# Gated attention and two MLPs on one core: attention by blocks of 384 tokens over four pairs with kept states

### Which function is being tuned?

```
q, k, v, f_logit: (4, 8, 768, 48)          batch, head, token, feature
f = 1 / (1 + exp(-f_logit))
state = zeros(48, 48) per batch and head
for t in range(768):
    state = f[t][:, None] * state + outer(k[t], v[t])
    y[t]  = q[t] @ state
x  = y by token: (3072, 384)
x  = max(0.01 h, h) @ w_out,  h = x @ w_in          w_in (384, 2048), w_out (2048, 384)
logits = x @ w_gate (8 experts); every expert takes its 384 tokens, greedily by the largest logit
out[tokens of e] = max(x @ w1[e], 0) @ w2[e]        w1 (8, 384, 1024), w2 (8, 1024, 384)
```

### What was edited?

Attention now goes by blocks of 384 tokens. A block is three chunks, all four pairs have buffers of their own (`qk`, `vals`, `state`, `y_pair` with a pair index), and the state at the end of the first block of a batch is kept and carried into the second. Within a group of two pairs the steps alternate: step n is of one pair, n + 1 of the other, and the state that a step needs is of two steps earlier. Each step is cut into `score` (scores, turned keys) and `settle` (update, y), and `settle(n - 1)` follows `score(n)`.

The scores of the two heads are two matmuls of 48 rows by 128 columns, one on the lower and one on the upper half of the array's rows, into two banks; `q_apart` and its copies go. The turned keys (`ps_k`) and the update (`ps_u`) have a bank each, the gate rows and the joined rows share one.

Stage one is written out over 128 slots without a hardware loop. The opening is the attention of the first block (12 steps) and three steps of the second, with the 16 `turn_out` beside it, two to a step from step 5 on; their inputs come through three tiles of 384 columns that ACT reloads (13 transfers on ACT's queue). The other 81 steps lie in slots 0 to 94, 12 in 14 slots. POOL splits w_in in 16 pieces of 384 columns. A block's end in `down` and in the experts' second product raises its semaphore once for each of the three row tiles, and the copies wait for each in turn.

```diff
-STEPS = PAIRS * CH
+PACE = 14
+CB = BLK // P
+STEPS = PAIRS * CB
+ALL_STEPS = BATCHES * BLOCKS * STEPS
...
-        qk = sb("qk", [P, 2, 3, SEQ])
+        qk = sb("qk", [P, PAIRS, 3, BLK])
...
+        def opening():
+            for m in range(2):
+                yield "logs", m
+            for m in range(2):
+                yield "cumulate", m
+            for m in range(2):
+                yield "factors", m
+                yield "scale", m
+            for m in (2, 3):
+                yield "logs", m
...
+            for n in range(STEPS):
+                yield "score", n
+                if n > 0:
+                    yield from settle(n - 1)
+                for what in beside.get(n, ()):
+                    yield what
+                for f in range(max(2 * n - 10, 0), max(2 * n - 8, 0)):
+                    yield "turn_out", f
+            yield from settle(STEPS - 1)
+            yield "split", 0, 0
+            for n in range(STEPS, STEPS + 3):
+                yield "score", n
+                if n > STEPS:
+                    yield from settle(n - 1)
+                yield "turn_out", FT - 2 + n - STEPS
+            yield "cumulate", 6
+            yield "split", 0, 1
+            yield "factors", 6
+            yield "split", 0, 2
+            yield "logs", 7
+            yield "scale", 6
...
+            for slot in range(NB * FT):
+                t, j = divmod(slot, FT)
...
+                yield "up", t, j
...
+                for n in at.get(slot, ()):
+                    yield "score", n
+                    yield from settle(waiting)
+                    waiting = n
...
+            def score(n):
...
+                reached(pe, scores_masked, n)
+                for h in range(2):
+                    rows = slice(64 * h, 64 * h + HD)
+                    last = nc.tensor.matmul(ps_heads[:, h, 0:P], qk[rows, hp, 1, chunk], qk[rows, hp, 0, chunk],
+                                            start=True, stop=True)
+                last.then_inc(scores_done, 1)
+                if has_keys(n):
+                    kb = keys_before(n)
+                    reached(pe, k_rows_ready, kb)
+                    nc.tensor.transpose(key_area, qk[0:HP, hp, 1, chunk], ident[0:HP, 0:HP]).then_inc(k_turned, 1)
+            def settle_step(n):
...
+                if has_keys(n):
+                    kb = keys_before(n)
+                    pe.wait_ge(k_rows_ready, kb + 1)
+                    if kb >= 1:
+                        pe.wait_ge(*update_read[kb - 1])
...
+                    if f + WIN < FT:
+                        act.dma_start(out_tile[:, f % WIN, :], w_out[(f + WIN) * P:(f + WIN + 1) * P, :])\
+                            .then_inc(out_tile_in[f % WIN], 16)
...
-                if s == ST - 1:
+                if s == ST - 1 or j == FT - 1:
                     last.then_inc(down_done, 1)
```

More of the change, by code:

```diff
@@ L192, in gated_attention_two_mlps @@
[L192 to L197, removed]
+        acc_banks = [ps_gate[:], ps_heads[:, 1, :], ps_u[:]]
+        x2_banks = [[ps_heads[:, 0, :], ps_h[0][:], ps_h[1][:]], acc_banks]
+        turn_row_banks = [ps_heads[:, 0, :], ps_k[:], ps_y[:]]
+        y_area = ps_y[0:2 * HD, 0:P]
+        update_area = ps_u[0:HP, 0:2 * HD]
@@ L532, in _ @@
         def _(pool):
[L534 to L535 removed]
+            nc.gpsimd.memset(vals[:, :, :, HD:2 * HD], 0.0).then_inc(consts, 1)
             nc.gpsimd.memset(gate_out[:], 0.0).then_inc(gate_out_zeroed, 1)
@@ L697, in set_apart @@
-            def set_apart(ab, hp):
-                act.wait_ge(q_scaled, ab * PAIRS + hp + 1)
-                if isinstance(ab, int) and ab == 0 and hp == 0:
-                    act.wait_ge(apart_zeroed, 1)
-                reached(act, scores_done, ab * STEPS + hp * CH)
-                for h in range(2):
-                    rows = slice(64 * h, 64 * h + HD)
-                    nc.scalar.activation(q_apart[rows, h, :], qk[rows, hp % 2, 0, :], ACT.Copy)\
-                        .then_inc(q_apart_ready, 1)
@@ L846, in _ @@
-            nc.scalar.preload_act_table_set("natural_log_exp_and_others")
-            both(act, body)
+            nc.scalar.preload_act_table_set("natural_log_exp_and_others")
+            for what, *a in schedule():
+                if what == "logs":
+                    logs(*a)
+                elif what == "factors":
+                    factors(*a)
+                elif what == "score" and has_keys(*a):
+                    copy_keys(*a)
+                elif what == "settle":
+                    copy_y(*a)
+                elif what == "ship":
+                    ship(*a)
+                elif what == "split":
+                    split_x(*a)
+                elif what == "up":
+                    leak(*a)
+                elif what == "gate" and a[1] == FT // 4 - 1:
+                    gate_rows(a[0])
+                elif what == "turn_out":
+                    turn_out(*a)
+                elif what == "split_out":
+                    round_out(*a)
+                elif what == "split_g":
+                    round_g(*a)
@@ L1374, in _ @@
-            both(pe, body)
+            for what, *a in schedule():
+                if what == "score":
+                    score(*a)
+                elif what == "settle":
+                    settle_step(*a)
+                elif what == "up":
+                    up(*a)
+                elif what == "gate":
+                    gate(*a)
+                elif what == "join":
+                    join_rows(*a)
+                elif what == "turn_out":
+                    turn_out(*a)
             def down(n, s):
```

813 lines of the change are left out of this document (365 added, 448 removed).

### What does the profiler show before the change?

How to read it: one execution, slowest core, us unless ns; L and a number is a source line. 1 busy time by engine, 2 the same in 40 slices (tenths; PEclk the granted TensorE clock), 3 DMA queues, 4 the chain that set the end, 5 groups by cost and what they waited for, 6 DMA issues and landing times.

```text
span 992.7 us, 16779 instructions
## 1 busy us (share of the span) xinstructions
PE 884.6 (89%) x5901; PEld 803.8 (81%) x5901; DVE 496.8 (50%) x1159; ACT 383.9 (39%) x778; POOL 226.9 (23%) x209
## 2 busy tenths in 40 slices
PE   2689798988989788999999999999984999999994
PEld 2678677877777677888888888888884999999994
DVE  7663655445553655445477787777841222212210
ACT  3363544344442544334322333332221444444430
POOL 7400000010000000021100000000003577777741
PEclk9596999999999999999999999999987999999998
DMA  8463544442544344156435444343342345545520
GB/s 212 136 136 66 115 112 108 114 129 72 117 115 126 109 95 95 65 197 196 170 96 184 120 135 146 113 125 101 102 135 72 96 144 174 174 152 165 162 69 24
DMA packets 69637, 123.49 MB, mean 124 GB/s; under 512 B 30928, under 2 KB 42000, under 8 KB 69584
## 3 DMA queue, kind: packets, MB, share of 16 engines
q1 hardware_dynamic: 55760, 72.38, 28.5%
q0 software_dynamic: 11456, 45.69, 12.8%
q10 hardware_dynamic: 2368, 4.72, 2.3%
HBM read 83.37 MB, written 34.67 MB: 119 GB/s over the span
## 4 chain that ended last, share of the span: by engine, by line
PE 67%; DVE 13%; issue 7%; ACT 6%; DMA 4%; POOL 2%; ACTq 0%; DVEq 0%; POOLq 0%
PE ps_h L1311 11%; PE ps_h L1313 10%; PE ps_h L1312 10%; PE ps_acc L1311 6%; PE ps_acc L1313 6%; PE ps_acc L1312 6%; PE ps_s L1267 3%; PE ps_k L1413 2%; PE ps_y L1277 2%; PE ps_acc L1346 2%; DVE cum_rel L913 2%; DMA w_raw<-w_in 2%; DVE g_lo L986 2%; ACT w_raw L778 1%; ACT q_apart L705 1%
## 5 line engine op out<-in xcount | busy, mean ns | idle before, releaser
L1311 PE MATMUL ps_h<-x_hi,w_hi 128*128 128x384 f32 x576 | 206.9, 359 | 6.0 <-DVE w_raw L968 4.5
L1312 PE MATMUL ps_h<-x_lo,w_hi 128*128 128x384 f32 x576 | 195.9, 340 | 0.0
L1313 PE MATMUL ps_h<-x_hi,w_lo 128*128 128x384 f32 x576 | 195.7, 340 | 0.0
L968 DVE TENSOR_TENSOR w_raw<-ps_h,w_raw 128x384 f32<-128x384 f32 x128 | 71.3, 557 | 144.8 <-ACT w_raw L778 144.5
L811 ACT ACTIVATE g_hi<-qk 128x384 fp32r<-128x384 f32 x128 | 67.0, 524 | 176.4 <-PE ps_h L1313 95.9
L1311 PE MATMUL ps_acc<-w_hi,g_hi 128*128 128x384 f32 x384 | 134.2, 350 | 0.0
L1313 PE MATMUL ps_acc<-w_hi,g_lo 128*128 128x384 f32 x384 | 130.2, 339 | 0.0
L1312 PE MATMUL ps_acc<-w_lo,g_hi 128*128 128x384 f32 x384 | 130.1, 339 | 0.0
L580 POOL DMA_DIRECT2D g_kept<-w_raw x64 | 34.8, 543 | 392.7 <-DVE w_raw L968 385.4
L1311 PEld LDWEIGHTS ps_h<-x_hi,w_hi 128*128 128x128 f32 x576 | 109.1, 189 | 14.8 <-issue 7.9
L1312 PEld LDWEIGHTS ps_h<-x_lo,w_hi 128*128 128x128 f32 x576 | 109.4, 190 | 0.0
(11 more groups left out here) (188 smaller groups left out, 1457.0 us busy)
## 6 DMA issues: line engine op xcount, KB each, us to landing
g_kept<-w_raw POOLq DMA_DIRECT2D x64, 384.0 KB, 2.6
qk<-g_kept SPq DMA_DIRECT2D x64, 384.0 KB, 3.2
w_raw<-w SPq DMA_DIRECT2D x32, 768.0 KB, 4.5
qk<-qkf SPq DMA_DIRECT2D x32, 288.0 KB, 5.4
qk<-qkf SPq DMA_DIRECT2D x32, 144.0 KB, 5.5
vals<-v SPq DMA_DIRECT2D x32, 144.0 KB, 6.5
x_rows<-cum_rel POOLq DMA_DIRECT2D x24, 192.0 KB, 4.2
w_raw<-w_in POOLq DMA_DIRECT2D x4, 768.0 KB, 8.0
```

The costliest lines, as they stand in the source:

```text
L968: nc.vector.tensor_tensor(g_full[:, j % RING, :], ps_h[j % 2][:, 0:BLK], g_full[:, j % RING, :], ALU.max).then_inc(g_ready, 1)
L1311: nc.tensor.matmul(to, a_hi, b_hi, start=start, stop=False)
L1312: nc.tensor.matmul(to, a_hi, b_lo, start=False, stop=False)
L1313: last = nc.tensor.matmul(to, a_lo, b_hi, start=False, stop=stop)
```

### How fast was the old version?

| | us |
|---|---|
| median of 3 timed executions | 987.8 (987.66 to 987.97) |
| profiled execution, its own time | 994.37 |
| span in the trace of that execution | 992.7 |
| PE busy / PEld busy | 884.6 (89%) / 803.8 (81%) |
| DVE / ACT / POOL busy | 496.8 (50%) / 383.9 (39%) / 226.9 (23%) |
| chain that ended last: PE, DVE, issue, ACT, DMA | 67%, 13%, 7%, 6%, 4% |

### What did the forecast say?

TensorE, busy 89% of the span, was taken as the bound. First `up` at 73, stage one 357 and remainder 501.8 us sum to 931.8 us of span, 933.5 profiled, less 6.6: 927 us, range 897 to 963.

### What happened to the run time?

Faster: a run takes 3.8% less time than it did.

The changed kernel takes 949.6 us (median of 4 executions, 948.6 to 952.0) against 987.7 of the kernel before (985.7 to 988.0, timed beside it): ratio 0.962, 95% interval 0.960 to 0.965. The forecast was 927.0, its range 897 to 963. The direction was right and the range holds the time; the likeliest case (910 to 943) does not. The profiled execution took 948.87 us, its span is 947.1.

What follows compares the result with a forecast made beforehand.

Steps and rivals of the forecast that it cites:

- First scores: Start of the opening: scaled q and k of pair 0 ready sooner, first scores at 14.5 us instead of 18.1.
- Stage one: Slots with 81 attention steps of 1.40 us, most waits gone: 357 us instead of 391.6, bounds 332 and 375.
- Rivals 1 and 5: Stage one: steps keep part of their waits, 949 or 978 us, 20%; or DVE sets the slot, 996 us, 5%.
- Scores in halves: Attention scores as two matmuls on array halves: +0.05 us a step, between -0.23 and +0.30.
- Rival 3: Score halves free of a switch and the opening short: 897 us; chance 10%.
- rival 4: Score halves run one after the other, +0.30 us a step for +0.05: 947 us; chance 5%.
- The opening: From first scores to first `up`: steps, turn_outs, closing chain and 3 us for low clock; `up` at 73 us, bounds 56 and 86.
- rival 2: Opening stays at the lower clock because waits leave PE idle often: first `up` at 86, 940 us; chance 12%.
- rival 1: Stage one steps keep half or all of their waits on DVE's order: 949 or 978 us; chance 20%.
- signs of being wrong: Stage one waits for L954 or L994 above 20 us, opening at 1.2 GHz throughout, or remainder changed over 4 us.
- ACT at 3.7 us a step: Opening steps 5 to 11: ACT's copies, issues and logs or factors take 3.7 us, plus 0.5 round trip.
- Remainder and execution: Down, routing and experts: 1.5 us less from earlier semaphores, 501.8 us; timed median 6.6 us below the profiled execution.

Runs made afterwards that it cites:

- the run with late keys: Changed kernel with the next step's keys turned at the end of a step, after DVE has read the update: 986.7 us, ratio 0.997.
- wide products: Changed kernel with the 48 gate products of the opening 128 columns wide instead of 8, same result: 934.4 us, ratio 0.945.
- fuller pauses: Changed kernel with 54 unread bf16 matmuls of 384 columns added where TensorE waited in the opening: 947.5 us.
- the kernel with wide products: Kernel before the change with its 48 gate products 128 columns wide instead of 8: 985.3 us, ratio 0.996.

### Why was the prediction right, and where not?

- **First scores:** 15.3 for 14.5 us, right. A shorter piece of POOL held DVE for less: the scaling of k beside it took 1.34 us, of 4.17 in the earlier trace rows.
- **Stage one:** 355.4 for 357 us, right in its parts: no wait of the keys, a step of 1.51 for 1.40 + 0.05 and some idle time, joins waiting 5.7 for 6 us; a slot alone took 1.57 for the 1.59 of the sum, some 3 us less. Its lower bound was added up wrongly: 106 - 19 + 240 is 327, not 332. The reason given (a bank each, an `up` between) is what the run with late keys shows. Rivals 1 and 5 have nothing in the waits of stage one: DVE is busy 210.7 of 355.4 us (59%), and no wait for a mask is seen.
- **Scores in halves:** +0.05 was forecast, +0.09 measured by a run; the size is near, and half of the reason was wrong. The four rows of the step shown do start in pairs, at 122.29 and again at 122.50, so the halves run beside each other. But the second pair starts 0.21 us behind the first and the next product 0.42 behind it (medians of the 80 steps of stage one with all four rows on record), where the prediction had 0.22 for both pairs: y's passes of 128 columns lie 0.11 apart. A pair side by side takes as long as two passes in a row. The entry costs 0.10 us more, not up to 0.3, and the two errors cancel, which is luck. Why a pair takes 0.21 us is not shown. Rival 3 falls; rival 4 falls by its price of +0.30, though its "one after the other" is what the time amounts to.
- **The opening, the step that failed:** "I add 3 us for a part at that level: first `up` at 73 us". The term was mis-sized: 59 us of the opening are recorded at 1.2 GHz, and the durations show some 10 more at its start. With the clock mostly back (wide products, order unchanged) the first `up` is at 78.0, so 16.7 of the 21.6 us missing are this term; the other 5 are not taken apart by a run (the dips that were left, and 6.7 us from the scores of step 11 to those of step 12, stand in them). It is rival 2, and larger than I made it: 94.6 instead of 86. Its bound took 15 steps of 4.51, the price of a step with one turn_out, for steps that now have two and cost 7.3. With 7 x 7.3 in that bound the first `up` would have come out at 86 + 7 x 2.8 = 106 us, so the measured value would have lain inside. And its reason ("waits between them leave PE idle often") was not the cause as far as the runs go: fuller pauses didn't keep the clock, and TensorE without a pause on record had half of it. The 8 columns of the products are what, once widened, gave it back in the same order. That more of them in a stretch made it worse than before the change is argued: with one to a step instead of two the clock was low as well. That the range holds the time is partly luck: its upper end of 963 came from rival 1, of which nothing was seen, and the lower remainder took off 4.7 us of what was missing. Of the signs of being wrong one came true: the remainder changed by 6.2 us, more than 4. The clock was low for most of the opening, not throughout.
- **ACT at 3.7 us a step, "nearly always busy":** wrong. ACT was busy 27.5 of the opening's 79.3 us. Its issues ran beside its copies: the one of 0.33 us at 60.78 starts with the copy of 0.49 at 60.77. The wait between the two turn_outs was there, 0.58 in the step shown, so the 4.2 us a step was still near the 4.1 to 4.6 of the run with wide products.
- **Remainder and execution:** 497.1 for 501.8. It is not the execution: the eleven kernels of the new form have 496.9 to 499.8 in their profiles, the two of the old form 503.3 and 501.8, so 2 to 6 us belong to the change, where 1.5 (0 to 3) was forecast. From the last product to the end it is 18.2 us for 19.4, so early semaphores give 1.2. The products of 384 columns lie a little closer, too: a slot alone took 1.56 to 1.57 us in the new form and 1.58 to 1.59 in the old, also in the kernel with wide products whose profiled execution was at its median. Why they do is open. Carrying the 6.6 us of the profiled execution over as an offset was wrong by 7.4 us; where in that execution they lay is not shown, its mean clock of 0.963 against 0.971 to 0.980 of executions near the median or below speaks for the opening.

What stays open: how TensorE's clock is decided. The runs show that the width of 48 small products moved it from 0.50 to full, not why it falls when it does; nor was it tried to turn w_out elsewhere, to share one bank in the new order, or to set q apart so that the 0.09 us a step could be had.

### What carries over to other kernels?

When a change puts narrow matmuls (8 columns against a full load of weights) closer together, price the stretch at 1.2 GHz first, with the new number of them in a step; busy time near 100% is no comfort. If such a product takes as long with 128 columns, repeat its operand to that width: in the changed kernel that one line gave 15 us, in the kernel before nothing that can be told. An order in which a product waits for another's slow reader costs a round trip each time; taking it away paid 33 us here, while splitting the array for two 48-row products cost 0.09 us a step.

### What was not expected of the hardware?

- TensorE busy 25.0 of 25.0 us at granted 0.50 for fp32 products of 8 and 128 columns, and back at full when the 8 became 128.
- A group of three fp32 products with 8 columns takes 0.83 us at full clock, with 128 columns 0.83 to 0.94.
- Two fp32 matmuls of 48 rows on two row halves start together, and each pair of passes of 128 columns still takes 0.21 us, where single passes in a row take 0.11 each.
- The kernel before varies by 1.3% between executions, with its mean granted clock (982.9 us at 0.980, 995.8 at 0.961), so one profiled execution can mislead by more than many an edit is worth.
- The recorded clock can miss the lower level: 1.00 in a stretch whose instructions took as long as at 0.50, up to the first change on record. That is 25 us in the changed kernel, 98 with one turn_out to a step, 104 with late keys. The mean clock inherits it: the ten executions with late keys have 0.948 to 0.986 and lie within 0.5% of each other.
